# Retention stage by sequence tiles of all head pairs, with row- and column-tiled matmuls, against the same stage by head pairs

**Profile.** How to read it: one execution, slowest core, us unless ns; L and a number is a source line. 1 busy time by engine, 2 the same in 40 slices (tenths; PEclk the granted TensorE clock), 3 DMA queues, 4 the chain that set the end, 5 groups by cost and what they waited for, 6 DMA issues and landing times.

```text
span 747.3 us, 11957 instructions
## 1 busy us (share of the span) xinstructions
PE 728.5 (97%) x4192; PEld 645.9 (86%) x4192; DVE 389.7 (52%) x817; ACT 225.9 (30%) x441; POOL 89.7 (12%) x96
## 2 busy tenths in 40 slices
PE   5999999899999999989999999999999999999998
PEld 4777778789998999888998999999899898989997
DVE  6877884744564547535854443534443444344442
ACT  2332212433343324331223222422332232224222
POOL 2222210110121012005910000000000000000000
PEclk9999999999999999999999999999999999999999
DMA  9987624200000000003300000100010010001001
GB/s 279 283 242 235 190 81 128 99 0 0 0 0 0 0 0 0 0 0 113 113 1 19 23 0 0 42 0 0 0 42 0 0 42 0 0 0 42 0 0 42
DMA packets 40239, 37.71 MB, mean 50 GB/s; under 512 B 2848, under 2 KB 29728, under 8 KB 40224
## 3 DMA queue, kind: packets, MB, share of 16 engines
q1 hardware_dynamic: 40224, 37.52, 15.8%
HBM read 32.79 MB, written 4.72 MB: 50 GB/s over the span
## 4 chain that ended last, share of the span: by engine, by line
PE 94%; DVE 3%; issue 1%; ACT 1%; POOL 0%; DVEq 0%; ACTq 0%; POOLq 0%
PE psum L772 26%; PE psum L760 26%; PE psum L719 14%; PE psum L693 12%; PE psum L639 6%; PE psum L665 4%; PE psum L660 2%; PE psum L648 2%; PE psum L705 2%; DVE lnT L563 1%; DVE gate L609 0%; DVE gs L613 0%; DVE stats L539 0%; DVE qbd L449 0%; DVE qbd L448 0%
## 5 line engine op out<-in xcount | busy, mean ns | idle before, releaser
L609 DVE SCALAR_TENSOR_TENSOR gate<-ramp 128x384 f32<-128x384 f32 x96 | 60.7, 632 | 161.5 <-ACT ramp L416 161.5
L772 PE MATMUL psum<-wa,gs 128*128 128x512 f32 x432 | 107.8, 393 | 1.1 <-DVE gs L613 1.1
L760 PE MATMUL psum<-ys,wb 128*128 128x384 f32 x576 | 108.8, 337 | 0.0
L719 PEld LDWEIGHTS psum<-lnT,wout 128*128 128x128 f32 x864 | 106.1, 194 | 2.4 <-DVE lnT L563 1.8
L719 PE MATMUL psum<-lnT,wout 128*128 128x256 f32 x864 | 106.5, 285 | 1.6 <-DVE lnT L563 1.6
L760 PE MATMUL psum<-ys,wa 128*128 128x384 f32 x576 | 106.5, 336 | 0.0
L760 PEld LDWEIGHTS psum<-ys,wb 128*128 128x128 f32 x576 | 102.4, 188 | 4.2
L693 PE MATMUL psum<-win,xs 128*128 128x512 f32 x432 | 105.0, 397 | 0.8 <-DVE xs L527 0.8
L772 PE MATMUL psum<-wb,gs 128*128 128x512 f32 x432 | 105.2, 392 | 0.0
L760 PEld LDWEIGHTS psum<-ys,wa 128*128 128x128 f32 x576 | 101.7, 188 | 3.0
L693 PEld LDWEIGHTS psum<-win,xs 128*128 128x128 f32 x432 | 80.2, 190 | 17.0 <-DVE xs L527 1.1
(11 more groups left out here) (50 smaller groups left out, 566.3 us busy)
## 6 DMA issues: line engine op xcount, KB each, us to landing
q<-qT SPq DMA_DIRECT2D x16, 288.0 KB, 3.0
kT<-kT SPq DMA_DIRECT2D x16, 288.0 KB, 3.8
out<-stage SPq DMA_DIRECT2D x18, 256.0 KB, 2.0
v<-v SPq DMA_DIRECT2D x16, 256.0 KB, 3.5
k<-k SPq DMA_DIRECT2D x16, 256.0 KB, 3.4
win_raw<-w_in SPq DMA_DIRECT2D x4, 512.0 KB, 4.8
wout_raw<-w_out SPq DMA_DIRECT2D x4, 512.0 KB, 5.6
wa_raw<-w_in SPq DMA_DIRECT2D x8, 256.0 KB, 2.6
```

What stands on the lines that cost most here:

```text
L609: dve.scalar_tensor_tensor(s, r, 1.0, r, ALU.min, ALU.mult).then_inc(sq2_done, 1)
L719: last = pe.matmul(ps_y[m % 2][:, 0:G1], wout[:, w, k, m * P:(m + 1) * P], lnT[:, x, k, :], start=(k == 0 and (w, x) == (0, 0)), stop=(k = ...
L760: last = pe.matmul(ps_a[f % 4][:, 0:G2], w[:, a, k * P:(k + 1) * P], ys[:, x, k, :], start=(k == 0 and (a, x) == (0, 0)), stop=(k == KM - ...
L772: last = pe.matmul(ps_o[t][:], gs[:, c % GS, x, t * P:(t + 1) * P], w[:, a, :], start=(c == 0 and (x, a) == (0, 0)), stop=(c == K2 - 1 and ...
```

**Old kernel.**

- median of three executions: 748.34 us (746.5 to 750.88)
- span of the profiled execution: 747.3 us
- TensorE matmul busy: 728.5 us (97%)
- VectorE busy: 389.7 us (52%)
- ScalarE busy: 225.9 us (30%)
- GpSimd busy: 89.7 us (12%)
- DMA: 37.71 MB
- retention stage, first to last matmul start: 8.37 to 113.37 us

**Modification.** The retention stage alone is rewritten; the feed-forward parts keep their instructions.

- The step is now a batch and a sequence tile, with all four head pairs: 5 steps a batch, 20 in all. Everything is written out without a hardware loop.
- `scores`: eight matmuls of 64 contraction rows (one per head), 128 stationary and 128 moving columns. The two heads of a pair stand in the upper and the lower 64 partitions of SBUF (row tiles) and write to two banks. No `qbd` and no zeroed blocks.
- `updates`: eight matmuls of 64 stationary and 64 moving columns; the two heads of a pair write to the upper and lower 64 partitions of PSUM (column tiles). They add up in one PSUM bank over the sequence tiles of a batch. ScalarE copies the bank (128 x 512) to one of three state buffers (`keep_state`).
- `retention_out`, one step behind: eight matmuls of the state (64 stationary, 128 moving columns), then eight of v, all column-tiled.
- `gamma ** i / 8` is multiplied to the query in place by GpSimd, ahead of the scores (`decayed`, beside that of v). `keep_x` is a ScalarE copy of 128 x 512.
- VectorE masks twice per step, 128 x 512 each.
- Loads: one DMA for q and k by feature (rows of 4 KB) and one for k and v by token (rows of 4 KB) per step, with one buffer per sequence tile, again let go by `out_done`. In batch 0 each step also loads its part of the query decay (256 KB).
- `w_in` is loaded and split inside the stage (`WIN_AT`), one DMA of 512 KB each. `w_out` is loaded behind the last retention load, each of four DMAs after the one before has landed; it is split behind the last `keep_x` (ScalarE, eight `hi_wout`) and behind `lo_x` (VectorE, eight `lo_wout`), ahead of the first exp and the first max in these queues. TensorE asks for it only behind `h` of tiles 0 and 1.

The core of the diff (TensorE, and what is new on ScalarE and VectorE):

```diff
+            def scores(b, t):
+                _, nq = SEQ_TILES[t]
+                i = step(b, t)
+                pe.wait_ge(q_ready, i + 1)
+                pe.wait_ge(qk_in[t], 16 * (b + 1))
+                if i >= 2:
+                    pe.wait_ge(masked, 2 * (i - 1))
+                for p in range(PAIRS):
+                    for h in range(2):
+                        last = pe.matmul(ps_scores[i % 2][h][0:nq, p * nq:(p + 1) * nq], qk_s[t][rows_of(h), 1, p, :],
+                                         qk_s[t][rows_of(h), 0, p, :], start=True, stop=True, skip_group_check=True)
...
+            def updates(b, t):
+                u = update(b, t)
+                pe.wait_ge(kv_in[t], 16 * (b + 1))
+                pe.wait_ge(v_ready, step(b, t) + 1)
+                if u:
+                    pe.wait_ge(state_ready, u)
+                for p in range(PAIRS):
+                    for h in range(2):
+                        last = pe.matmul(ps_update[rows_of(h), block_of(p, h)], kv_s[t][:, 0, block_of(p, h)],
+                                         kv_s[t][:, 1, block_of(p, h)], start=(t == 0 and p == 0), stop=True,
+                                         skip_group_check=True)
...
+            for b in range(BATCH):
+                for t in range(NT):
+                    scores(b, t)
+                    if t < UPDATES:
+                        updates(b, t)
+                    if (b, t) != (0, 0):
+                        retention_out(*divmod(step(b, t) - 1, NT))
...
+            for b in range(BATCH):
+                for t in range(NT):
+                    if t < UPDATES:
+                        keep_state(b, t)
+                    if (b, t) != (0, 0):
+                        keep_x(*divmod(step(b, t) - 1, NT))
+                    if (b, t) in WIN_AT:
+                        hi_win(WIN_AT.index((b, t)))
+            keep_x(BATCH - 1, NT - 1)
+            for k in range(K1):
+                hi_wout(k)
...
             lo_x(0, 0)
             lo_x(1, 1)
-            for n in range(STEPS - KEEP_LAG, STEPS):
-                keep_x(BATCH - 1, n)
+            for k in range(K1):
+                lo_wout(k)
...
-            pe.wait_ge(w1_lo, BATCH * W1_PIECES)
+            pe.wait_ge(win_lo, KM)
             for j in range(2):
                 h_half(j, j, 0)
                 h_half(j, j, 1)
+            pe.wait_ge(x_ready, STEPS)
+            pe.wait_ge(wout_lo, K1)
```

More of the change, by code:

```diff
@@ L172, in build, with step, update @@
         FREE = 1
-        LAG = 3
-        def after(eng, what, count):
-            if not isinstance(count, int) or count > 0:
-                eng.wait_ge(what, count)
-        W1_PIECES = 3
+        WIN_AT = ((1, 4), (2, 2), (3, 0), (3, 3))
+        def step(b, t):
+            return b * NT + t
+        def update(b, t):
+            return b * UPDATES + t
         block = ctx.enter_context(nc.Block())
@@ L235, in load_chunk @@
                 sp.dma_start(raw[:, 1, 1, :], w_out2[c * P:(c + 1) * P, :]).then_inc(w2_in, 16)
[L238 to L239 removed]
+            sp.wait_ge(out_done, STEPS)
             for c in range(K2):
@@ L348, in _, with keep_state, keep_x @@
-            for piece in range(W1_PIECES):
-                hi_w1(BATCH - 1, piece)
+            def keep_state(b, t):
+                u = update(b, t)
+                act.wait_ge(update_done, u + 1)
+                if u >= STATES:
+                    act.wait_ge(out_done, step(*divmod(u - STATES, UPDATES)) + 2)
+                act.activation(state[:, u % STATES, :], ps_update, ACT.Copy).then_inc(state_ready, 1)
+            def keep_x(b, t):
+                t0, nq = SEQ_TILES[t]
+                i = step(b, t)
+                act.wait_ge(out_done, i + 1)
+                act.activation(acts[:, :, b * SEQ + t0:b * SEQ + t0 + nq],
+                               ps_out0[i % 2][:, 0:PAIRS * nq].rearrange("p (c q) -> p c q", c=PAIRS),
+                               ACT.Copy).then_inc(x_ready, 1)
@@ L525, in lo_x @@
+            for b in range(BATCH):
+                for t in range(NT):
+                    mask_scores(b, t)
+                    if (b, t) in WIN_AT:
+                        lo_win(WIN_AT.index((b, t)))
             def lo_x(n, j):
@@ L670, in batch0 @@
-            def batch0(b, first):
-                for n in range(STEPS):
-                    scores(b, n)
-                    if n >= LAG:
-                        retention_out(b, n - LAG)
-                    elif not first:
-                        retention_out(b - 1, n - LAG + STEPS)
-            batch0(0, True)
-            with pe.Fori(1, BATCH) as b:
-                batch0(b, False)
-            for n in range(STEPS - LAG, STEPS):
-                retention_out(BATCH - 1, n)
+            pe.wait_ge(zeroed, 2)
@@ new lines, in retention_out @@
+            def retention_out(b, t):
+                _, nq = SEQ_TILES[t]
+                i = step(b, t)
+                if i >= 2:
+                    pe.wait_ge(x_ready, i - 1)
+                if t:
+                    s = update(b, t - 1)
+                    pe.wait_ge(state_ready, s + 1)
+                    for p in range(PAIRS):
+                        for h in range(2):
+                            pe.matmul(ps_out0[i % 2][rows_of(h), p * nq:(p + 1) * nq],
+                                      state[:, s % STATES, block_of(p, h)], qk_s[t][:, 0, p, :],
+                                      start=(p == 0), stop=False, skip_group_check=True)
+                pe.wait_ge(v_ready, i + 1)
+                pe.wait_ge(masked, 2 * (i + 1))
+                for p in range(PAIRS):
+                    for h in range(2):
+                        last = pe.matmul(ps_out0[i % 2][rows_of(h), p * nq:(p + 1) * nq], kv_s[t][0:nq, 1, block_of(p, h)],
+                                         ret[0:nq, i % 2, h, p, 0:nq], start=(t == 0 and p == 0), stop=True,
+                                         skip_group_check=True)
+                last.then_inc(out_done, 1)
@@ L685, in _ @@
+            for b in range(BATCH):
+                for t in range(NT):
+                    scores(b, t)
[3 more added lines that the diff above has]
+                        retention_out(*divmod(step(b, t) - 1, NT))
+            retention_out(BATCH - 1, NT - 1)
             TERMS = ((0, 0), (0, 1), (1, 0))
```

315 lines of the change are left out of this document (123 added, 192 removed).

**Estimate beforehand.** TensorE was taken to bound the retention stage; 6.4 + 2.8 + 63.8 + 1.5 ends it at 74.5, 38.9 us earlier. Span 747.3 - 38.9 + 2.2 = 710.6, median 1.0 above: 711.6, say 712, range 702 to 727.

**Effect.** Run time went down by 5.2%.

The changed kernel takes 710.45 us (median of 4 runs, 709.63 to 711.68). The kernel before, run beside it, takes 749.61 us (4 runs, 746.5 to 751.09). The ratio is 0.9478, with an interval of 0.9457 to 0.9499. The forecast was 712 with a range of 702 to 727. The profiled run took 710.56 us with a span of 708.8.

What follows compares the result with a forecast made beforehand.

Steps and rivals of the forecast that it cites:

- Rival 1: Retention scores: row tiles don't run at the same time, 13 to 15 us more, 726 us; chance 0.2.
- Rival 2: Retention stage: every TensorE pass has a floor near 0.06 us whatever its columns, 720 us; chance 0.17.
- Rival 3: Retention stage: one load and one matmul take 0.11 us even where two tiles stream, 777 us, slower; chance 0.04.
- first matmul: Stage start: TensorE begins at 6.4 us, after a load landing at 5.3 and GpSimd's 1.1.
- half speed at the start: First microseconds of the stage: some 5.6 us of TensorE passes at half speed, until about 14 us, lose 2.8.
- passes, four batches: TensorE's matmul passes and mode changes in the stage: 15.96 us a batch, 63.8 in all.
- waits of TensorE: Behind batch 0, TensorE waits for queries and v standing behind batch 0's loads: 1.5 us.
- The fifth rival: Stage passes: 64-column pairs at 0.055 us and mode changes without an open weight load, 5.6 us less, 705; chance 0.12.
- the sentence "Hidden" on VectorE: Retention steps: VectorE's two masks, 1.44 us a step, fit under TensorE's 3.6 and cost nothing.
- Behind the stage: After retention: the first max waits behind `w_out` splits in VectorE's queue, 2.2 us lost, bounds 0 and 4.
- The fourth: Retention stage: loads pace it, 22.2 MB at 0.30 MB/us, stage ending at 80, 717 us; chance 0.12.
- one row against it: L648 before the change: passes using the same rows have a load and a matmul in 0.11 us, so loads hide.

Runs made afterwards that it cites:

- e4: Changed kernel with both heads' scores reading the upper 64 partitions, so they share one row tile: 724.72 us, ratio 0.9674.
- e5: Changed kernel with both heads' updates, state and v matmuls writing to one column tile: 741.3 us, ratio 0.9903.
- e1: The changed kernel run again unaltered, as the control: 712.39 us, ratio 0.9504 to the kernel before.
- e2: Changed kernel with the keys not loaded again in batches 1 to 3, half of each retention load left out: 707.81 us, ratio 0.9444.
- e7: Changed kernel with the query decay put back on the output, by VectorE, GpSimd decaying v alone: 709.78 us, ratio 0.9495.
- e3: Changed kernel with the tail tile's unread key rows not loaded, only v (128 KB of 256 KB): 708.63 us, ratio 0.9463.
- e10: Changed kernel with only v of the tail loaded, `w_out` loaded back to back and split in gaps, VectorE's `w_in` split one step later: 708.65 us.
- e9: The changed kernel unaltered, run once more beside combinations of edits: 711.7 us, ratio 0.9502.
- e8: Changed kernel with k and v read in rows of 512 bytes again: 719.4 us, ratio 0.9606.

**Why the prediction came out as it did.**

**Which mechanism.** The main one held: the stage was bound by TensorE's passes, tiling lets two heads stream at the same time, and the stage is shorter by what that saves. It ended at 74.33, forecast 74.5. e4 and e5 show it by taking it away: without row tiles the stage is 15.4 us longer, of which 4 are a longer half pace at the start, without column tiles 31.7. Rivals 1, 2 and 3 are out by these two.

**The terms of the stage.** Four were mis-sized, and nearly cancel:

| term | forecast | measured | from |
|---|---|---|---|
| first matmul | 6.4 | 6.84 |, order of time |
| half speed at the start | 2.8 | 4.0 | chain |
| passes, four batches | 63.8 | 59.1 | chain, 4 x 14.78 |
| waits of TensorE | 1.5 | 3.8 | 67.49 - 63.71 |
| sum | 74.5 | 73.7 | stage's end 74.33 |

0.6 us are left. Some of it stands around the waits, where the chain has the scores ahead of the wait at 44.27 with 1.16 for 1.09 us and the updates behind it with 0.69 for 0.61.

- *Passes, -4.7.* All of it is in the price of a pair of 64-column passes. I took 0.08, between 0.055 and 0.13; it is 0.059. Seven kinds a batch have it, 7 x (0.64 - 0.47) x 4 = 4.8. I had reasoned that a 64-column weight load would not quite hide under 0.055. It hides. The 128-column pairs (0.88), the change of mode (0.36 there and back forecast; 0.21 + 0.14 measured) and the scores as row tiles (0.88) were right. (The count of changes was not: in the tail, where v reads only 64 rows, it has a change of its own of 0.14, and the scores ahead of it pay 0.14 and not 0.21. The sum is the same to 0.02 a batch.) The fifth rival was right in its mechanism (it took 0.055) and wrong in its time, because its 5.6 us did not come out at the end (and 711.6 - 5.6 is 706, not its 705).
- *Half speed, +1.2.* The first two steps have 2.08 for 1.09 twice, 1.05 for 0.61, 1.71 for 0.88 and 1.40 for 1.09, and once more an update: 4.0 us. I had put 5.6 us of such time, 2.8 lost. The slow passes go on to about 16 us here, past the 14 that I read off the kernel before: 9.4 us of them, where the steady part takes 5.4. The point moves: it is at 15 in e1, at 17 in e2, at 13 in e7, where TensorE starts 2 us earlier, and at 24 in e4. What sets it is not settled by these runs.
- *Waits, +2.3.* I had one cause, loads behind batch 0. There are four, and they add up to 3.74: 0.97 at 10.97, where the second scores wait for GpSimd, and GpSimd had waited for a load of decay; 0.87 at 45.14 (a load of q, then VectorE and GpSimd in each other's way); 1.23 at 62.82 (the same two); 0.67 at 73.72 (masks behind the split of `w_in`). So TensorE waits on the loads twice behind batch 0 where I had once. By e2 the loads are worth 2.0 to 2.4 us behind batch 0, and by e3 half of the tail's bytes are worth as much. The step that failed is the sentence "Hidden" on VectorE: 1.44 us of masks and 1.2 of a split are well under 3.45 as a sum, but the split stands *ahead* of the masks in the queue and waits there for ScalarE, and in the last step the masks are due 1.02 + 0.87 + 0.47 = 2.4 us behind the scores. e10, which changes that order, has no such wait: v follows at once on the state's passes. e3 and e9, without that edit, have it with 0.68 and 0.67. On GpSimd both prices were taken from the earlier trace rows, a v pass that meets no other operation. Alone, a q pass takes 1.27 us and not 1.10, and where it or the v pass meets the split of `w_in` it takes up to 1.82 and 1.98.
- *First matmul, +0.4.* GpSimd began at 5.48, 0.2 behind the 5.3 that I had for the load, and its pass took 1.26 instead of 1.1.

**Behind the stage: forecast 2.2 us lost, measured 0.2 to the first y group, by luck.** The step itself is right: the first max came 7.6 us behind the stage (8.1 forecast, 5.8 before), behind the split of `w_out` in VectorE's queue, and the second transposes 1.8 us later than before, relative to the stage. What I left out is that the last load would be its cause and not the splits alone: it landed 5.5 us behind the end, inside the bounds (up to 4 lost) but not in the middle. Then TensorE's clock gave 1.6 us back: in the earlier trace rows the transposes take 1.87 and run at the low level, in the profiled run after they take 1.09. The control e1 is at the low level again for part of this stretch, and is 2.1 us longer in its profiled span. What follows, to the end of the span, takes 605.65 us, 605.3 before, so 0.5 are lost behind the stage in all. The median stands 710.45 - 708.8 = 1.65 us above the span, where I had 1.0. So the term of the first chain should be read as 1.8 and not as 0.2, and the 712 of the forecast is as near to e1 and e9 (712.39, 711.7) as 710.45 is.

**The rivals.** The fourth, loads that pace the stage, is half true: the share of 1.03 at 359 GB/s in 6.84 to 59 us says that the queues are full, but by e2 TensorE loses only 2.0 to 2.4 us by them behind batch 0. With 512-byte rows, 8 to 9 us more (e8). The reason that I gave against it, the length of rows, was the right one.

**Weight loads.** The page "TensorE: Matmul & The Clock Gate" of the Trainium skill (part 3, What overlaps and what doesn't) has a weight load overlap a matmul in flight only where the row group differs. I had set one row against it, and the changed kernel bears the row out further. These are groups of 0 to 80 us, with the matmul and weight loads of v against masked scores (columns: busy, mean ns of one):

```profile
L663 PE MATMUL psum<-ret,kv 128*64 128x128 f32 x256 | 17.7, 282 | 0.0
L663 PEld LDWEIGHTS psum<-ret,kv 128*64 128x64 f32 x256 | 15.2, 143 | 0.0
```

Column tiles share their rows. Two loads of 143 ns and two matmuls of 282 go by every 0.11 us, which they could not if each load stood in the open. e5's single column tile has one load and one matmul in the same 0.11.

**What to carry to other kernels.**

A form of matmul that multiplies zeros to keep two heads apart is worth replacing by row or column tiles: two tiles streamed together at the pace of one at each width tried here, and the price is the change of mode, 0.35 us there and back, so work of one mode belongs together. Once the bound engine is twice as quick, don't cost the others by their sums: look at what stands ahead of each due operation in its queue, what VectorE and GpSimd do at the same moment, and which loads carry bytes that nobody reads. And check the clock level of the same stretch in both traces before a difference of 1 or 2 us is given a cause.

**What the runs showed of the hardware.**

- Tiled float32 passes: 0.11 us a pair at 128 moving columns, 0.059 at 64, for column tiles and, at 128, for row tiles; the same as for one untiled pass. A pass of 64 columns went by every 0.029 us.
- VectorE and GpSimd on overlapping operations: 1.23 became 2.19 us and 1.04 became 1.98. The Trainium skill's page "SBUF — State Buffer" (Who interferes with whom) has the two share one pair of ports, which one operation holds alone, for VectorE with two inputs there against GpSimd reading there. The trace agrees: the q pass that was first kept its 1.28 us, the split took 1.07 behind its end, and the v pass 0.91 behind the split's.
- While the tail's k and v, in 64 partitions, were on their way, the core's rate fell from 400 to about 200 GB/s for 4 to 5 us; with half their bytes (e3) the dips shortened and the stage was 1.8 us shorter. That the 64 partitions are the cause is argued.
- With k and v in rows of 512 bytes, half of the traffic, full queues moved 310 GB/s; with all in rows of 4 KB, 359.
- The page's granted clock of 1.00 stands beside passes at half pace in the first 16 us (24 in e4), as in the earlier trace rows; and the clock at the second transposes differs between executions of one kernel, 3.68 or 5.29 us for the same work.
